# Order of row scatters and of the products in the first expert stretch of a fused attention and mixture-of-experts kernel

## What was changed

In every group the scatters go out by row tile (both places of tile 0, then of tile 1, then of tile 2) after both sets of places are known, and each row tile has a semaphore of its own; whoever writes a tile of `x_rows` again waits for that tile alone, while the reading of rows and the writing of the row's weights wait for all three. In the first stretch TensorE's order was: second products of tiles 0 and 1, transposes of tiles 3 and 4, second product of tile 2, first product of the late rows, second product of tile 3. It becomes: second products of tiles 0 and 1, with the two transposes put in behind the last two of tile 1's eight chunks (f = 6 and 7), first product of the late rows, second products of tiles 2 and 3. VectorE's order follows: the low parts of tiles 3 and 4 before it takes results 0 and 1, and result 2 after the low parts of the late rows' first product.

```diff
--- before.py
+++ after.py
@@ -800,7 +800,7 @@
         rank_done = sem("rank_done")
         route_step = sem("route_step")
         slots_ready = sem("slots_ready")
-        x_sent = sem("x_sent")
+        x_sent = [sem(f"x_sent{t}") for t in range(TT)]
         zeros_set = sem("zeros_set")
         heads_zeroed = sem("heads_zeroed")
         out_zeroed = sem("out_zeroed")
@@ -944,9 +944,11 @@
                 sp.dma_start(piece(k)[0], source(0, k)).then_inc(second_loaded[k - PIECES], 16)
 
             sp.wait_ge(ab_done, FC * GROUPS)
-            sp.wait_ge(x_sent, 16 * 2 * TT * (GROUPS - 1))
+            for t in range(TT):
+                sp.wait_ge(x_sent[t], 16 * 2 * (GROUPS - 1))
             load_first_x(range(AHEAD))
-            sp.wait_ge(x_sent, 16 * 2 * TT * GROUPS)
+            for t in range(TT):
+                sp.wait_ge(x_sent[t], 16 * 2 * GROUPS)
             load_first_x(range(AHEAD, TILES))
             sp.wait_ge(planned, 1)
             second = expert(1)
@@ -975,13 +977,13 @@
             pool.wait_ge(heads_zeroed, 16 * E)
             with pool.Fori(0, GROUPS) as g:
 
-                for k in range(2):
-                    pool.wait_ge(slots_ready, 2 * g + k + 1)
-                    pool.sem_inc(waited, 1)
-                    for t in range(TT):
+                pool.wait_ge(slots_ready, 2 * g + 2)
+                pool.sem_inc(waited, 1)
+                for t in range(TT):
+                    for k in range(2):
                         nc.gpsimd.indirect_dma_start(
                             out=rows_dram, out_offset=bass.IndirectOffsetOnAxis(ap=slot_idx[:, k, t:t + 1], axis=0),
-                            in_=x_rows[:, t, :], in_offset=None).then_inc(x_sent, 16)
+                            in_=x_rows[:, t, :], in_offset=None).then_inc(x_sent[t], 16)
 
             zero = consts[:, C["zero"]:C["zero"] + 1]
 
@@ -1154,8 +1156,8 @@
                         high_x(0, 0)
                         high_x(0, 1)
                     act.wait_ge(x_done, TT * g + t + 1)
-                    if t == 0 and not first:
-                        act.wait_ge(x_sent, 16 * 2 * TT * g)
+                    if not first:
+                        act.wait_ge(x_sent[t], 16 * 2 * g)
                     nc.scalar.copy(x_rows[:, t, 0:M], ps_x[t % 2][:]).then_inc(x_taken, 1)
 
             def high_next(g):
@@ -1224,13 +1226,13 @@
                 low_h(0, 6, PARTS_FIRST)
                 low_h(0, 7, PARTS_FIRST)
                 plan_experts(nc, dve, plan_step, planned, counts, consts, C, REGION, plan, plan_room)
+                for j in range(AHEAD, TILES):
+                    low_x(0, j)
                 for j in range(AHEAD - 1):
                     take_y(0, None, j)
-                for j in range(AHEAD, TILES):
-                    low_x(0, j)
-                take_y(0, None, AHEAD - 1)
                 for q in range(FC, UNITS):
                     low_h(0, q, PARTS_FIRST)
+                take_y(0, None, AHEAD - 1)
                 for j in range(AHEAD, TILES):
                     take_y(0, None, j)
                     for k in (range(AHEAD) if j == AHEAD else range(AHEAD, TILES)):
@@ -1311,7 +1313,8 @@
                 if f == 5:
 
                     if not (isinstance(g, int) and g == 0):
-                        dve.wait_ge(x_sent, 16 * 2 * TT * g)
+                        for t in range(TT):
+                            dve.wait_ge(x_sent[t], 16 * 2 * g)
                     dve.wait_ge(e2_ready, g + 1)
                     link(nc.vector.tensor_scalar(t1["den"][:], t1["e2"][:], 1.0, 1e-9, ALU.add, ALU.add), base)
                     link(nc.vector.reciprocal(x_rows[:, :, M + 1], t1["den"][:]), base)
@@ -1458,6 +1461,8 @@
                     for lhsT, rhs in ((hT_high, ew2_high), (hT_high, ew2_low), (hT_low, ew2_high)):
                         mm = nc.tensor.matmul(ps_y[j % YS][:], lhsT[:, f, rows], rhs[:, f], start=(n == 0), stop=(n == 3 * FC - 1))
                         n += 1
+                    if before is None and j == 1 and f >= FC - (TILES - AHEAD):
+                        turn_x(0, f - FC + TILES)
                 mm.then_inc(y_done, 1)
 
             def first_stretch():
@@ -1465,10 +1470,8 @@
                 first_product(0, None, 0)
                 second_product(0, None, 0)
                 second_product(0, None, 1)
-                for j in range(AHEAD, TILES):
-                    turn_x(0, j)
+                first_product(0, None, 1)
                 second_product(0, None, 2)
-                first_product(0, None, 1)
                 second_product(0, None, 3)
                 for j in range(AHEAD):
                     turn_x(1, j)
```

## The program it belongs to

```python
# x: 2304 tokens x 512 (after attention)
h = (x @ w1) * (x @ w2) @ w3            # 1024 wide
x = h @ w_out                           # 2304 x 512, the tokens of the experts
noisy_logits = x @ w_gate + log1p(exp(x @ w_noise)) * noise
top2 = argpartition(-noisy_logits, 2, axis=1)[:, :2]
top2_w = softmax over the two chosen (+1e-9 in the denominator)
for e in range(8):
    for k in range(2):
        mask = top2[:, k] == e
        h = maximum(x[mask] @ e_w1[e], 0)       # first product, 512 -> 1024
        out[mask] += top2_w[mask, k] * (h @ e_w2[e])   # second product, 1024 -> 512
```

## Baseline

| | |
|---|---|
| time, median of 3 runs | 1118.63 us (1118.21 to 1120.06) |
| the profiled execution's own time | 1117.31 us |
| its span | 1115.5 us |
| mean granted TensorE clock | 0.986 of full speed |
| PE busy | 1053.4 us (94%) |
| PEld busy | 952.0 us (85%) |
| POOL busy | 548.7 us (49%) |
| DVE busy | 469.6 us (42%) |
| ACT busy | 380.2 us (34%) |

### One profiled run, no edit

How to read it: one execution, slowest core, us unless ns; L and a number is a source line. 1 busy time by engine, 2 the same in 40 slices (tenths; PEclk the granted TensorE clock), 3 DMA queues, 4 the chain that set the end, 5 groups by cost and what they waited for, 6 DMA issues and landing times.

```text
span 1115.5 us, 18353 instructions
## 1 busy us (share of the span) xinstructions
PE 1053.4 (94%) x6192; PEld 952.0 (85%) x6193; DVE 469.6 (42%) x1063; ACT 380.2 (34%) x926; POOL 548.7 (49%) x400
## 2 busy tenths in 40 slices
PE   4999999988999999999989999799999999999996
PEld 3878888876798989898969888688989898989895
DVE  5778788875522424242413482222222222222221
ACT  5777777774421222231312341111211111111110
POOL 8677777760000020202020222986878787878752
PEclk9999999999999999999989999899999999999998
DMA  7765555535398010101030225544444445453303
GB/s 178 198 136 129 120 124 127 127 74 179 104 346 330 1 58 0 57 0 57 0 132 1 86 76 201 123 149 99 149 95 145 99 133 112 137 108 124 46 1 47
DMA packets 71000, 122.87 MB, mean 110 GB/s; under 512 B 8104, under 2 KB 25648, under 8 KB 70960
## 3 DMA queue, kind: packets, MB, share of 16 engines
q1 hardware_dynamic: 60712, 97.03, 29.6%
q0 software_dynamic: 9920, 24.72, 11.0%
q10 hardware_dynamic: 328, 0.59, 0.2%
HBM read 81.01 MB, written 36.59 MB: 105 GB/s over the span
## 4 chain that ended last, share of the span: by engine, by line
PE 65%; POOL 3%; DVE 1%; issue 1%; DMA 1%; ACT 0%; POOLq 0%; DVEq 0%; ACTq 0%
PE ps_turn L1459 11%; PE ps_b L1435 10%; PE ps_x L1435 10%; PE ps_a L1512 9%; PE ps_b L1512 9%; PE ps_x L1530 7%; PE ps_small L1459 7%; PE ps_small L1407 1%; PE ps_a L1415 1%; POOL expert_rows L982 1%; DMA expert_rows<-x_rows,slot_idx 1%; PE ps_turn L1397 1%; POOL w_high L991 1%; POOL w_low L997 1%; POOL out L1039 0%
## 5 line engine op out<-in xcount | busy, mean ns | idle before, releaser
L982 POOL DMA_INDIRECT expert_rows<-x_rows,slot_idx x36 | 43.4, 1206 | 313.0 <-DVE slot_idx L1335 303.8
L1039 POOL DMA_INDIRECT out<-y_tile,out_rows x40 | 63.4, 1584 | 76.5 <-DVE y_tile L1200 72.2
L388 ACT ACTIVATE probs<-scores,neg_max 128x128 f32<-128x128 f32 (+4 forms) x160 | 91.7, 573 | 21.7 <-DVE neg_max L312 21.5
L274 DVE TENSOR_TENSOR pT_low<-turned,pT_high 128x128 fp32r<-128x128 f32 (+4 forms) x160 | 77.9, 488 | 31.5 <-ACT pT_high L350 28.7
L1069 ACT CAST xT_high<-ps_a 128x512 fp32r<-128x512 f32 x40 | 23.2, 588 | 192.0 <-PE ps_a L1415 192.0
L312 DVE TENSOR_REDUCE neg_max<-scores 128x1 f32<-128x128 f32 (+4 forms) x160 | 85.2, 533 | 5.0 <-PE scores L442 4.8
L1435 PE MATMUL ps_b<-xT_high,w_high 128*128 128x256 f32 (+3 forms) x256 | 78.6, 307 | 6.0 <-POOL w_low L997 6.0
L455 PE MATMUL turned<-ident_a,probs 128*128 128x128 f32 (+1 forms) x480 | 75.7, 267 | 8.2 <-DVE pT_low L274 8.0
L350 ACT CAST pT_high<-turned 128x128 fp32r<-128x128 f32 (+4 forms) x160 | 67.9, 424 | 33.2 <-PE turned L455 31.4
L1342 DVE TENSOR_TENSOR prod<-ps_b,prod 128x384 f32<-128x384 f32 x48 | 26.8, 558 | 123.9 <-ACT prod L1137 123.9
L441 PE MATMUL scores<-k_parts,q_high 128*128 128x128 f32 (+2 forms) x192 | 65.9, 348 | 13.2 <-ACT k_again L407 10.3
(11 more groups left out here) (219 smaller groups left out, 3092.3 us busy)
## 6 DMA issues: line engine op xcount, KB each, us to landing
spare<-e_w SPq DMA_DIRECT2D x16, 1024.0 KB, 7.9
w_raw<-e_w SPq DMA_DIRECT2D x16, 1024.0 KB, 9.6
expert_rows<-zeros SPq DMA_DIRECT2D x8, 1290.0 KB, 15.2
ex_rows<-expert_rows SPq DMA_DIRECT2D x40, 258.0 KB, 3.8
q_raw<-qT SPq DMA_DIRECT2D x34, 288.0 KB, 4.2
k_raw<-kT SPq DMA_DIRECT2D x34, 288.0 KB, 5.5
out<-zeros SPq DMA_DIRECT2D x11, 512.0 KB, 10.3
k_again<-k_parts POOLq DMA_DIRECT2D x16, 288.0 KB, 3.1
```

The source lines that it names most:

```text
L274: nc.vector.tensor_tensor(pT_low[j][:, 0:i + 1, i * P:i * P + R], turned[t % TURNED][:, 0:(i + 1) * R].rearrange("p (c r) -> p c r", r=R), ...
L388: nc.scalar.activation(like_scores(probs[0:R, slot, 0:W], t), tile_scores(t), ACT.Exp, bias=neg_max[0:R, t:t + 1], accum_out=row_sum[hp % ...
L1039: nc.gpsimd.indirect_dma_start(out=out, out_offset=bass.IndirectOffsetOnAxis(ap=out_rows[:, j:j + 1], axis=0), in_=y_tile[j][:], in_offset ...
```

## Measured

The kernel now needs 1.4% less time.

| | before | after |
|---|---|---|
| median | 1118.42 us (1117.35 to 1120.06, 4 runs) | 1102.19 us (1100.23 to 1103.99, 4 runs) |
| the profiled execution | 1117.31 us | 1101.08 us |
| its span | 1115.5 us | 1099.2 us |
| mean granted TensorE clock | 0.986 | 0.988 |

The ratio of after to before is 0.9855, 95% interval 0.9839 to 0.9871: 16.2 us, or 1.4%, off by the medians. The four runs of before include the three shown with its profile.

A forecast was written before the change was run, and what follows sets the result against it. From 300 us on TensorE sets the end, so its idle time is lost one for one. Scatters 7.7 us plus first stretch 7.4 us give 15.1 us, from 1118.6 to 1103.5 us, range 1099 to 1109.5 us.

The forecast's parts named there:

- two sums: Scatters in the groups 7.7 us, first stretch 7.4 us; together 15.1 us off.
- The scatters, forecast 7.7 us: Copy into x_rows: with a semaphore per tile and tile 0's scatters first, waits and slow clock go, 7.7 us.
- 5.9 us of waits: TensorE behind the copy into x_rows: about 5.9 us of the 6.1 us in three waits should go.
- 1.8 us of slow clock: The 24 products behind the x_rows wait take 7.29 us against 5.49 us one group earlier; about 1.8 us should go.
- traffic that delays the last: The first copy needs only the first two of six scatters, sent before this traffic; the last takes 7.71 us to land.
- The first stretch, forecast 7.4 us: A 5.75 us second product behind the start of POOL's cuts shrinks TensorE's 6.0 us wait to about 0.3 us; 7.4 us.
- 1.7 us of slow clock: First 24 products after the wait for POOL's cuts took 4.55 us, the next 2.88 us; that 1.7 us should go.
- The wait ahead of the moved first product: First stretch: waiting for the late rows' low parts costs about what y_tile's wait did, near 1 us; no term.
- The way to the other side: Late rows not landed when tile 1's early transposes ask; TensorE stops, cuts start later, 1121 us; slower given 0.03.
- No give-back: Nothing after the first stretch has slack to lose, so all 15.1 us should reach the end.

## Afterwards

### Why the prediction was right, and which terms were off

**The cause.** The kernel went from 1118.4 to 1102.2 us (ratio 0.9855, interval 0.9839 to 0.9871) because two long waits of TensorE, the engine that sets the end from 300 us on, were nearly taken away, and with each the slow clock behind it. One was 4.8 us in the fifth group (6.1 us with two smaller waits in the sixth, now 0.2 us), for a copy that may not write its row tile before the earlier scatters have read it. The other was 6.0 us after the first stretch, for the POOL's cuts of the next weights, now 0.6 us. With the scatters' part alone the kernel took 1109.4 us, with the first stretch's part alone 1112.1 us; each removed its own wait and left the other standing (6.0 us for the cuts, 5.5 us of 6.1 us for the copy), and each gained by its trace what it gains in the whole change, 8.7 and 6.6 us. The prediction of 1103.5 us (1099 to 1109.5) held, 1.3 us above the measured median. Its two sums, 7.7 and 7.4 us, were 1.0 us small and 0.8 us large by the traces (8.7 and 6.6 us), so it is partly luck that their total of 15.1 us comes so near the 15.3 us of the traces.

**The scatters, forecast 7.7 us.** The forecast: each tile waits only for its own two scatters, so 5.9 us of waits and 1.8 us of slow clock go. With this part alone 8.7 us went. The wait for x_rows fell to 0.2 us, and the 24 products behind the old long wait went from 7.29 to 5.49 us. By the two traces the fifth group (group 4) gave 7.4 us and the sixth (group 5) another 1.3 us. The term was 1.0 us small. Nearly all of that is a term the forecast did not have: the four transposes right behind each wait also ran slowly, 1.12 us where they now take 0.44 us in the fifth group, and 0.66 us where they take 0.44 us in the sixth. The interval alone (6.6 to 12.3 us of 1118.1) would leave more open than this.

The forecast gave the order and the semaphores one common credit. The runs separate them. Semaphores for each tile with the scatters in the old order took 1113.5 us, 4.6 us off instead of 8.7. In the old order tile 0's second scatter is fourth. Its issue began 1.5 us ahead of that of a 2 MB load of weights, but its packets moved only behind the first of the load's, and it landed 8.5 us after its start; TensorE still stood 1.8 us. In the new order the issues of the first two scatters start 4.8 and 3.5 us ahead of the load's (557.87 and 559.14 against 562.64 us), the packets of the first three scatters have moved before the load's begin at 563.6 us, and the copy of tile 0 follows its own product without a wait for them. Tile 1's copy still waits for its scatters until 570.30 us, but TensorE turns that tile only at 575.28 us. These account for about 2 us of the 4.1 us between 8.7 and 4.6; the rest is not shown, part of it in the trace being slow clock that varies from execution to execution.

The forecast's "traffic that delays the last" scatter was right and is now shown, with the difference that it delays the last three of the six. In the kernel before, the first packets of the load moved between 564.5 and 565 us, and none of the last three scatters' before 569 us. With only that load held until the scatters had landed, the last scatter took 2.8 us instead of 7.7, the long wait vanished, and the kernel took 1111.8 us. The page "DMA: Bandwidth & Descriptors" of the Trainium skill (section "Queues, rings and completion order") states that each DMA engine serves the queue rows it has work for in turn, packet by packet. The trace agrees once the scatters' packets move at all: from 568 to 570 us of the kernel with the semaphores in the old order it has 133 packets of scatters and 195 of the load. It does not show it before that: there only the load's packets moved for the first 3.5 us, and for 4 us or more in the kernel before. A scatter beside the load takes 7.0 to 8.5 us in five kernels where it takes 2.8 us alone.

**The first stretch, forecast 7.4 us.** The forecast: a second product of 5.75 us behind the start of the POOL's cuts shrinks the wait from 6.0 to about 0.3 us, and 1.7 us of slow clock go with it. The two traces show 6.6 us, and with this part alone 6.1 us went. The order of products is the mechanism. The POOL's chain of cuts with two scatters between them is 20.1 us long before and 20.2 us after; from its start to the point where TensorE runs out of work it was 14.3 us and is now 19.7 us. The same wait answers to the other side too: with the chain shortened to 16.4 us, by moving two scatters behind it, and TensorE's order as before, it fell from 6.0 to 2.4 us. Three small terms were off:

- The wait left over is 0.6 us, not 0.3 us. The product moved behind the start of the cuts takes 5.5 us when it has no wait of its own, not the 5.75 us it took right behind a wait; and TensorE starts 0.2 us after the last cut ends.
- The clock gave 1.4 us, not 1.7 us: the first 24 products took 3.13 us where the next take 2.88 us, though the granted clock is 1.00. The 0.25 us left is not slow clock; it stands behind every stop here, as in the 3.14 us behind the wait for xT_low.
- The wait ahead of the moved first product was called no term, near 1 us against near 1 us. It is 1.4 us for xT_low where there had been 1.2 us for y_tile, so it costs 0.2 us. Putting the late rows' transposes between the last products of the second tile saves as little: with them behind all products of that tile the wait is 1.6 us.

**The way to the other side.** The fear was that the late rows would not have landed when the early transposes ask for them, with 1121 us at the end. No wait for them shows, in the changed kernel nor with the first stretch's part alone, where the scatters kept their old order.

**No give-back.** The forecast that all of it reaches the end held: from the second set of 24 products of the next stretch to the end of the span is 398.3 us before and 398.4 us after. The 1.0 us that the profiled executions differ ahead of group 3 (the fourth) lies before the first wait that the change removes.

Open is how the 16.2 us divide to better than a microsecond: the intervals of the single parts are each some 6 us wide, and what is finer rests on one trace of each kernel. The clock's part is the least certain: the 24 products behind the wait of 6.0 us took from 4.38 to 5.49 us in four traces, and those behind the wait of 4.1 to 4.8 us for the copy from 6.31 to 7.45 us.

### What to carry to other kernels

When a buffer has several readers in flight, give each part of it a semaphore of its own and send first what is needed first: the narrower wait alone was worth 4.6 us here, with the order 8.7 us. When an in-order engine waits for a long chain on another engine, look for the instruction that starts the chain and move independent work behind it; 5.5 us of work moved took 5.4 us of the wait away. Ask what else the DMA engines carry while a wait is open, since holding one load back by 5 us gave 6.4 us where the new scatters gave 8.7 (the two intervals overlap). A transfer is ahead of another only when its packets are, not when its issue begins first.

### What the runs showed of the hardware

- A scatter whose issue begins ahead of a big load's can still move behind it. With a semaphore for each tile and the old order, the fourth scatter's issue began at 559.52 us and took 2.22 us, that of the 2 MB load began at 560.97 us. The load's packets moved from 562 us, the last three scatters' from after 565.5 us, and the fourth landed at 568.02 us, 8.5 us after its start. In the kernel before, the sixth, begun 2.4 us after the load, took 7.7 us; with the load held back it took 2.8 us.
- The POOL spent 2.21 us on the issue of that group's fourth scatter also with the load held back, where the other five took 0.97 us each; so the load is not what makes it long.
- A short stop can cost as much clock as a long one. The three lines show stretches behind TensorE's wait for the POOL's cuts, of 6.0 us (kernel before), 2.4 us (cuts ahead of POOL's scatters) and 0.6 us (kernel after). Columns: stretch, its length, then busy us (instructions) of PE, PEld, DVE, ACT and POOL, PE clock, DMA share, GB/s.

```profile
712.00:717.00 5.00, 4.39 (x25) 4.40 (x25) 0.42 (x1) 0.38 (x1) 4.23 (x4) 0.61 0.65 195
```

```profile
709.00:714.00 5.00, 5.00 (x31) 5.00 (x31) 0.76 (x2) 0.77 (x2) 4.36 (x3) 0.68 0.92 248
```

```profile
697.00:702.00 5.00, 4.35 (x37) 4.34 (x37) 1.99 (x4) 1.46 (x4) 4.22 (x4) 1.00 0.67 195
```

  The mean of 0.61 is a mix of the two levels, 0.5 (1.2 GHz) and 1.0 (2.4 GHz). After 2.4 us of wait the 24 products took 4.64 us, after 6.0 us 4.55 us (4.38, 5.49 and 5.30 us in three other traces with that wait), after 0.6 us 3.13 us. In the kernel with a semaphore for each tile and the old order of scatters the clock fell to 0.76 from 636 to 642 us behind waits of 0.24 and 0.78 us, which had cost nothing in the other traces. So the price of a small wait is not read from its length alone, and a change that shortens a wait can keep the clock loss whole.
